# The order of VectorE's keys, SyncE's tail copies, the first ELU step and the bonus row in a kernel of linear attention and two feed-forward stages

**Profiler page.** How to read it: one execution, slowest core, us unless ns; L and a number is a source line. 1 busy time by engine, 2 the same in 40 slices (tenths; PEclk the granted TensorE clock), 3 DMA queues, 4 the chain that set the end, 5 groups by cost and what they waited for, 6 DMA issues and landing times.

```text
span 707.8 us, 14591 instructions
## 1 busy us (share of the span) xinstructions
PE 695.5 (98%) x5755; PEld 595.0 (84%) x5755; DVE 337.2 (48%) x795; ACT 173.2 (24%) x304; POOL 198.6 (28%) x250
## 2 busy tenths in 40 slices
PE   8799999999999999999999999999999999999998
PEld 5699999999998888888888888888788888788886
DVE  7876776767421323141313152332565455645454
ACT  1231111111142111331111321213342324422232
POOL 8878555555353000350001520003500004400000
PEclk9999999999999999999999999999999999999999
DMA  8956554444253000130000320001400002001011
GB/s 231 254 158 183 154 139 117 114 111 117 68 177 103 1 0 0 59 119 0 0 0 0 96 82 0 0 0 44 133 1 0 0 0 67 22 1 44 4 40 44
DMA packets 26398, 47.53 MB, mean 67 GB/s; under 512 B 4160, under 2 KB 15728, under 8 KB 26224
## 3 DMA queue, kind: packets, MB, share of 16 engines
q1 hardware_dynamic: 26064, 46.70, 22.2%
q10 hardware_dynamic: 288, 0.20, 0.1%
HBM read 43.31 MB, written 2.38 MB: 65 GB/s over the span
## 4 chain that ended last, share of the span: by engine, by line
PE 88%; DVE 5%; DMA 2%; SPq 2%; POOL 1%; issue 1%; ACT 1%; ACTq 0%; POOLq 0%; DVEq 0%
PE psW L823 10%; PE psW L824 9%; PE psW L825 9%; PE psH L823 8%; PE psH L824 8%; PE psH L825 8%; PE psA L824 6%; PE psA L825 6%; PE psA L823 6%; PE psY L824 4%; PE psY L825 4%; PE psY L823 4%; PE psA L853 3%; PE psY L886 2%; PE psY L903 1%; DMA arena<-in_r_t 1%
## 5 line engine op out<-in xcount | busy, mean ns | idle before, releaser
L410 POOL TENSOR_TENSOR w_lo<-raw,w_hi 128x768 fp32r<-128x768 f32 x48 | 90.5, 1896 | 349.5 <-ACT w_hi L712 349.1
L823 PE MATMUL psW<-h_hi,w_hi 128*128 128x512 f32 (+1 forms) x384 | 136.7, 356 | 2.0 <-DVE h_lo L681 1.9
L825 PE MATMUL psW<-h_hi,w_lo 128*128 128x512 f32 (+1 forms) x384 | 134.0, 349 | 0.0
L824 PE MATMUL psW<-h_lo,w_hi 128*128 128x512 f32 (+1 forms) x384 | 134.0, 349 | 0.0
L823 PE MATMUL psH<-x,w_hi 128*128 (+1 forms) x324 | 111.0, 343 | 2.2 <-DMA x<-x 2.1
L825 PE MATMUL psH<-x,w_lo 128*128 (+1 forms) x324 | 110.8, 342 | 0.0
L824 PE MATMUL psH<-x,w_hi 128*128 (+1 forms) x324 | 110.8, 342 | 0.0
L823 PEld LDWEIGHTS psW<-h_hi,w_hi 128*128 128x128 f32 x384 | 72.4, 189 | 14.4 <-issue 2.9
L825 PEld LDWEIGHTS psW<-h_hi,w_lo 128*128 128x128 f32 x384 | 72.5, 189 | 9.4
L824 PEld LDWEIGHTS psW<-h_lo,w_hi 128*128 128x128 f32 x384 | 72.5, 189 | 9.2
L641 DVE SCALAR_TENSOR_TENSOR h_lo<-psA,h_hi 128x512 fp32r<-128x512 f32 x36 | 24.9, 691 | 102.1 <-ACT h_hi L734 102.1
(11 more groups left out here) (110 smaller groups left out, 992.3 us busy)
## 6 DMA issues: line engine op xcount, KB each, us to landing
raw<-in_w_units SPq DMA_DIRECT2D x48, 384.0 KB, 3.0
arena<-in_rows SPq DMA_DIRECT2D x20, 288.0 KB, 2.8
arena<-in_v_l SPq DMA_DIRECT2D x20, 240.0 KB, 3.7
arena<-p_scratch SPq DMA_DIRECT2D x1, 2304.0 KB, 10.3
out<-acc SPq DMA_DIRECT2D x9, 256.0 KB, 2.1
arena<-in_k_t SPq DMA_DIRECT2D x20, 112.0 KB, 2.5
arena<-in_r_t SPq DMA_DIRECT2D x20, 112.0 KB, 3.5
arena<-in_rows SPq DMA_DIRECT2D x40, 48.0 KB, 2.7
```

Source lines behind the costliest of these rows:

```text
L410: nc.gpsimd.tensor_tensor(w_lo[:, f, :], raw[:, f % RAW, :], w_hi[:, f, :].bitcast(F32), ALU.subtract).then_inc(w_done, 1)
L823: pe.matmul(o, a_hi, b_hi, start=start, stop=False, skip_group_check=True)
L824: pe.matmul(o, a_hi, b_lo, start=False, stop=False, skip_group_check=True)
L825: return pe.matmul(o, a_lo, b_hi, start=False, stop=stop, skip_group_check=True)
```

**Old kernel.**

| | before |
|---|---|
| time, median of 3 | 708.22 us (708.19 to 712.35) |
| the profiled execution | 709.6 us, its span 707.8 us |
| TensorE busy | 695.5 us, 98% |
| VectorE busy | 337.2 us, 48% |
| ScalarE busy | 173.2 us, 24% |
| GpSimd busy | 198.6 us, 28% |
| granted TensorE clock | 1.0 in every stretch |

**Computes.**

```python
def attn(r, k, v, w, u):                     # B,H,S,D = 2,8,768,48
    state = zeros(B, H, D, D)
    for t in range(S):
        cur = (u * k[:, :, t]) outer v[:, :, t]
        y[:, :, t] = r[:, :, t] @ (state + cur)
        state = w[:, None] * state + k[:, :, t] outer v[:, :, t]
def moe(x, probs, w1, w2):                   # 1536 tokens, 384 wide, 4 experts, 1024 hidden
    p = probs / (probs.sum(-1, keepdims=True) + 1e-09)
    return sum(p[:, e:e+1] * (relu(x @ w1[e]) @ w2[e]) for e in range(4))
def ffn(x, w_in, w_out):                     # 2048 hidden
    h = x @ w_in
    g = where(h > 0, h, exp(min(h, 0)) - 1)
    return g @ w_out
out = ffn(moe(attn(r, k, v, w, u) as tokens x (H*D)))
```

**Patch.** VectorE makes the keys and queries of unit u + 2 at the end of its round instead of after the mask, and keys(1) before dots(0). The copies of the first tails go from ScalarE's queue to SyncE's, in two groups: those of the second head after one evacuation, those of the first head after three; load_nat(5) and the fourth weight unit follow them. At the last tile of the last expert the three gated sums are first multiplied out of psW into three buffers, one is added, and the other two are added within ELU's first step. The bonus row is loaded as one row and broadcast to 128 partitions by a TensorE matmul with ones and a ScalarE copy. A split unit's halves signal the end of their copies one by one. The warm-up matmuls ahead of scores(0) are put elsewhere.

```diff
...
         pr2 = acc[0:DP, free:free + GP * CH].rearrange("p (g t) -> p g t", g=GP)
         gateT = acc[0:E * (TOK // P), free + GP * CH:free + GP * CH + P]
 
+        un_row = pb0[0:1, 2 * VL:2 * VL + GP * D2]
+        ones = pb0[0:1, 2 * VL + GP * D2:2 * VL + GP * D2 + P]
+
         psH2 = [ps(f"psH{i}") for i in range(2)]
         psA = [ps(f"psA{i}") for i in range(2)]
         psW2 = [ps(f"psW{i}") for i in range(2)]
...
 
         w_in = sem("w_in")
         un_in = sem("un_in")
+        ones_done = sem("ones_done")
+        un_mm = sem("un_mm")
+        un_done = sem("un_done")
         ident_got = sem("ident_got")
         lmask_got = sem("lmask_got")
         dp_in = sem("dp_in")
...
             split = u % GP == GP - 1
             return [slice(0, D), slice(HP, DP)] if split else [slice(0, DP)]
 
+        def copied(u, i):
+
+            return u + u // GP + i + 1
+
         def x_unit(k, u, rows):
 
             t, qq = divmod(u, GP)
             return x3[rows, k, :] if qq == 0 else x[rows, k, qq - 1, t * TW:(t + 1) * TW]
 
-        def tails(t):
+        def tails(t, heads=(0, 1)):
 
             part = HP - D
             return [(x[HP * hd + D:HP * (hd + 1), :, g, t * TW:(t + 1) * TW].bitcast(F32),
                      x3[HP * hd + part * g:HP * hd + part * (g + 1), :, :].bitcast(F32))
-                    for hd in range(2) for g in range(KT)]
+                    for hd in heads for g in range(KT)]
 
         def y_unit(rows):
             return psY[rows, 0:TW]
...
 
             sp.dma_start(wc[:, :], w_t).then_inc(w_in, 16)
             load_rk(0)
-            sp.dma_start(un[:, :, :].rearrange("p i d -> p (i d)"), u_row.broadcast_to([P, GP * D2])).then_inc(
-                un_in, 16)
+            sp.dma_start(un_row, u_row).then_inc(un_in, 16)
             load_nat(0)
             sp.dma_start(ident[:, :], ident_in).then_inc(ident_got, 16)
             load_rk(1)
...
             load_rk(4)
             load_nat(4)
             load_vl(3)
+            sp.wait_ge(xlo_done, 1)
+            for to, rows in tails(0, (1,)):
+                sp.dma_start(to, rows).then_inc(moved, 16)
             load_weights(2)
+            load_rk(5)
+            sp.wait_ge(xlo_done, GP - 1)
+            for to, rows in tails(0, (0,)):
+                sp.dma_start(to, rows).then_inc(moved, 16)
+            load_nat(5)
             load_weights(3)
-            load_rk(5)
-            load_nat(5)
             load_vl(4)
             load_vl(5)
             load_rk(EARLY)
...
                 for p in range(0, P, SC):
                     nc.gpsimd.memset(nat[b][p:p + HS, K_BEFORE:, :], 0.0).then_inc(padded, 1)
             wait(pool, padded, 2 * EARLY + 1)
-            wait(pool, un_in, 16)
+            wait(pool, un_done, 1)
             products(0)
             wait(pool, table, TABLES)
             queries_for_states(0)
...
                     ins.then_inc(st_done, 1)
 
             def evacuate(u):
-                dve.wait_ge(xhi_done, u + 1)
-                for rows in heads_of(u):
+                for i, rows in enumerate(heads_of(u)):
+                    dve.wait_ge(xhi_done, copied(u, i))
                     ins = nc.vector.tensor_tensor(x_unit(1, u, rows), y_unit(rows), x_unit(0, u, rows).bitcast(F32),
                                                   ALU.subtract)
                 ins.then_inc(xlo_done, 1)
...
                 nc.vector.tensor_tensor(to[:, 2, :], psW2[1][:, 0:TW], p, ALU.mult).then_inc(w0_free, 1)
 
             nc.vector.memset(am[:, :, :], 0.0).then_inc(warm, 1)
+            nc.vector.memset(ones, 1.0).then_inc(ones_done, 1)
             nc.vector.memset(vv[:, :, :, :, :, D:HP].rearrange("p b a c h d -> p (b a c h) d"), 0.0).then_inc(padded, 1)
             link(nc.vector.memset(pw[:, :, 0:1], 1.0))
             dve.wait_ge(w_in, 16)
...
             dve.wait_ge(pr_done, 2)
             keys(0)
             queries(0)
+            keys(1)
             dots(0)
-            keys(1)
             queries(1)
             for u in range(LAG):
                 if u:
...
                 t, r = divmod(u - LAG - 1, GP)
                 if t >= 0 and r == GP - 1:
                     sums(t)
-                if u + 2 < NU:
-                    keys(u + 2)
-                    queries(u + 2)
                 if j < JS:
                     low_step(j)
                 if u < NU:
...
                     low_step(j + 1)
                 if u + 1 < NU:
                     dots(u + 1)
+                if u + 2 < NU:
+                    keys(u + 2)
+                    queries(u + 2)
             dve.wait_ge(w0_free, 2 * TG)
             dve.sem_inc(w_free, KT)
 
+            def gate_out(G, i, o, to):
+                v = NT * (G - 1) + i
+                dve.wait_ge(w_mm, KT * v + o + 1)
+                nc.vector.tensor_tensor(to, psW[o][:, 0:TT], pb[:, ds(TOK * (G - 1) + TT * i, TT)],
+                                        ALU.mult).then_inc(w_free, 1)
+
+            def add_out(G, i, o, gated_out):
+                v = NT * (G - 1) + i
+                dve.wait_ge(w_free, KT * v + (KT + o + 1))
+                a = accT[:, ds(i, 1), o, :].rearrange("p i t -> p (i t)")
+                nc.vector.tensor_tensor(a, a, gated_out, ALU.add).then_inc(acc_done, 1)
+
             def relu_tile(G, i, after=None):
                 t = NT * G + i + T_LEAD
-                v = NT * (G - 1) + i
                 for f in range(U8):
                     dve.wait_ge(hhi_done, U8 * t + f + 1)
                     nc.vector.scalar_tensor_tensor(
...
                     if after and f == 4:
                         after()
                 dve.wait_ge(pb_in, 16)
+                if isinstance(G, int) and i == NT - 1:
+                    return
                 for o in range(KT):
-                    dve.wait_ge(w_mm, KT * v + o + 1)
-                    nc.vector.tensor_tensor(gated[:, o % 2, :], psW[o][:, 0:TT],
-                                            pb[:, ds(TOK * (G - 1) + TT * i, TT)],
-                                            ALU.mult).then_inc(w_free, 1)
-                    dve.wait_ge(w_free, KT * v + (KT + o + 1))
-                    a = accT[:, ds(i, 1), o, :].rearrange("p i t -> p (i t)")
-                    nc.vector.tensor_tensor(a, a, gated[:, o % 2, :], ALU.add).then_inc(acc_done, 1)
+                    gate_out(G, i, o, gated[:, o % 2, :])
+                    add_out(G, i, o, gated[:, o % 2, :])
 
             def split_sum(t):
                 dve.wait_ge(x2hi_done, t + 1)
...
                     relu_tile(G, i)
             for i in range(NT):
                 relu_tile(E - 1, i, (lambda: split_sum(i - 1)) if i else None)
-
-            def elu_tile(G, t, after=None):
+            last = [gated[:, 0, :], gated[:, 1, :], neg[:, 1, :]]
+            for o in range(KT):
+                gate_out(E - 1, NT - 1, o, last[o])
+            add_out(E - 1, NT - 1, 2, last[2])
+
+            def elu_tile(G, t, after=None, rest=None):
                 e = NT * (G - E)
                 for f in range(U8):
                     n = U8 * t + (U8 * e + f + 1)
...
                     nc.vector.scalar_tensor_tensor(out=elu[:, s, :], in0=psH[f % RING][:, 0:TT], scalar=0.0,
                                                    in1=neg[:, s, :], op0=ALU.max,
                                                    op1=ALU.add).then_inc(elu_done, 1)
+                    if rest and f == 0:
+                        rest(0)
                     dve.wait_ge(hhi_done, U8 * t + (U8 * (NT * G + T_LEAD) + f + 1))
                     nc.vector.tensor_tensor(h_lo[:, f % RING, :], elu[:, s, :], h_hi[:, f % RING, :].bitcast(F32),
                                             ALU.subtract).then_inc(hlo_done, 1)
+                    if rest and f == 0:
+                        rest(1)
                     if after and f == 4:
                         after()
                 for o in range(KT):
...
                     else:
                         nc.vector.tensor_tensor(a, a, psW[o][:, 0:TT], ALU.add).then_inc(w_free, 1)
 
-            elu_tile(E, 0, lambda: split_sum(NT - 1))
+            elu_tile(E, 0, lambda: split_sum(NT - 1), lambda o: add_out(E - 1, NT - 1, o, last[o]))
             with dve.Fori(1, NT) as t:
                 elu_tile(E, t)
             for G in range(E + 1, G_ALL):
...
                 if u % GP == 0 and u:
                     act.wait_ge(moved, MOVES * (u // GP))
                 for rows in heads_of(u):
-                    ins = nc.scalar.copy(x_unit(0, u, rows), y_unit(rows))
-                ins.then_inc(xhi_done, 1)
+                    nc.scalar.copy(x_unit(0, u, rows), y_unit(rows)).then_inc(xhi_done, 1)
 
             def high_part(G, f):
                 act.wait_ge(raw_in[f % RAW], 16 * (2 * G + f // RAW + 1))
...
                 act.wait_ge(acc_done, KT * (NT * (E - 2) + t + 1))
                 nc.scalar.copy(x2_tile(0, t), sum_tile(t)).then_inc(x2hi_done, 1)
 
```

(20 more changed lines are left out.)

**After the run.** Run time went down by 0.98%.

The changed kernel takes 701.65 us (median of 6, 701.42 to 703.13) against 708.23 us before (median of 6, 706.12 to 712.35): the ratio is 0.9902 with a 95% interval of 0.9875 to 0.993. The forecast was 702.1 us, 698.5 to 706.0.

The account below looks back on a forecast made before the run. TensorE was taken to bound nearly the whole span at full granted clock. Gains of 1.0 (start), 1.6 (tails), 2.2 (loop) and 1.3 us (ELU boundary) sum to 6.1, so 708.2 becomes about 702.1 us, range 698.5 to 706.0.

Parts of the forecast that it names:

- the four terms: The only places to win, where TensorE waits or is paced by another engine; counted together at 6.1 us.
- the start: Before the first mask: keys(1) move into VectorE's idle time ahead of dots(0), and the bonus load is shorter; 1.0 us.
- the tails: First expert step: TensorE's 2.1 us wait for the copies x to x shrinks, the last evacuation still ending it; 1.6 us.
- the loop: With keys last, VectorE's waits for the next unit's queries no longer delay the state update and carried product; about 2.2 us.
- the ELU boundary: TensorE's 1.9 us wait behind the gated sums shrinks as two of three additions move behind ELU's first step; 1.3 us.
- its way to be slower: SyncE's wait for the third unit's evacuation delays weights and rows, so TensorE waits in the first expert's steps; about 712 us.

**Why the prediction was right.**

The time came out at 701.65 us against 702.1 us forecast, but not by the four terms as counted, and one cause was not in the sum. Between the first trace of the kernel before and that of the changed kernel, 8.0 us apart, the start gave 0.12 us for the 1.0 counted, the tails 1.04 for 1.6, the loop 3.62 for 2.2 and the ELU boundary 1.8 for 1.3, and 1.43 us came where nothing was counted. The directions and the largest term were right; that the sum of 6.1 us came so near the measured 6.6 is in part luck, since the misses cancel.

**The main cause is that VectorE's keys and queries come last in its round.** In the old place they stood ahead of the state update, and where their load was late enough, TensorE's carried product (a unit's queries times the state of the units before it) waited for the update. With the keys alone put back into the changed kernel it took 710.65 us, slower than the kernel before (ratio 1.0025, 1.0009 to 1.0041); VectorE waited 26.9 us for the loads, and in the trace the eighteen units from the scores of unit 5 to those of unit 23 took 146.18 us, of which some 2.6 go to a fall of the clock after one such wait. With the keys last they took 140.50 to 140.52 us in all four kernels that had them last. The prediction counted 2.2 us for this; the stretch was 144.12 us in one trace of the kernel before, 142.45 us in another, and 141.90 us in one with only idle products added, so the term measures 1.4 to 3.6 us from one execution to the next, and the 2.2 lie inside. The mechanism was as forecast: the wait of 3.52 us for the load is gone, and the carried product of the same unit fell from 1.28 to 0.61 us. Which unit loses varies: in the second trace of the kernel before that product took 0.61 us too, and two later ones took 1.19 and 1.18.

**The parts are not a sum.** The keys moved alone, in the kernel before, gave a ratio of 0.9953, about half of the gain; the whole change gave 0.9902; the change without the keys 1.0025. SyncE's new list holds unit 6's query load back from 24.42 to some 33 us, since it first issues the tails' copies and stands for the third evacuation. The prediction named just this stand of SyncE as its way to be slower, at about 712 us, through the weights and the rows; with the keys in the old place the kernel did take 710.65 us, through the queries' load. With the keys last VectorE no longer waits for any query load in the loop.

**The clock was missing from the forecast.** The prediction took TensorE to be at the full granted clock throughout, from one trace. The first trace of the kernel before is the exception: in 17 of 19 executions on one chip, and in all 10 of another session, its mean granted clock was 0.993 to 0.998. A second trace shows why: after TensorE stood 2.13 us for the tails' copies, its granted clock was 0.50, half of full speed, for some 3 us. In the kernel before with the keys last alone the half clock lasted some 6 us after a wait of 2.27 us. What that costs is read from the start of the first expert step to the scores of unit 5, the same work in every run: 5.03 and 4.99 us at full clock (kernel before, first trace, and changed kernel), 6.28 and 7.65 us in these two traces. In the changed kernel 1.11 us of waiting are left there and the clock stays 1.0. Filling the wait with idle products in the kernel before made it 1.7 us faster (ratio 0.9974, 0.9961 to 0.9986), at a mean clock of 0.999 to 1.0. The clock is not all that spreads the times of the kernel before: its two executions at 1.0 in the session of 19 took 708.66 and 708.79 us, inside the range of the others. The Trainium skill, "TensorE: Matmul & The Clock Gate", section "Part 1: The HAM clock gate", says that the throttled state is the default and activity releases it, on a window that runs free of the program. The traces fit this, without testing it: nearly the same wait, 2.08 and 2.13 us, left the clock at 1.0 once and halved it once.

**The tails.** Counted were 1.6 us, with the last evacuation still ending the wait. That holds: the step starts 0.1 us after that evacuation's end. The wait itself fell only from 2.08 to 1.11 us, about 1.0 us. With the first tails' copies and SyncE's list put back the changed kernel took 704.88 us (ratio to before 0.9937, against 0.9902 for the whole change), 2.5 to 3.2 us more, though in its trace the wait grew by half a microsecond only: there 2.75 us more went by from the step's start to unit 5's scores, mostly at half clock. That the clock is the whole of it is not shown, since one of its four executions had a mean clock of 1.0 and took 705.54 us.

**The start is the term that failed.** Counted was 1.0 us, for VectorE's keys of unit 1 made before its products for unit 0 (dots(0)); 0.12 us came by unit 2's scores, which is less than the 0.36 us between the four traces that have the old start. The step that broke is the aside that the bonus row "must now pass TensorE and ScalarE ahead of the tables": it was seen and not priced. ScalarE waits 4.26 us for the row, VectorE's first keys start at 7.24 us instead of 4.69, and dots(0) at 10.21 instead of 9.43, so the 1.07 us that the early keys(1) win are nearly spent. With the row broadcast by DMA again and the keys(1) still early the first mask came 1.03 us sooner and the kernel took 700.96 us: this part of the change loses 0.7 us by the medians, 1.1 by the ratios (0.9887 against 0.9902, whose intervals overlap).

**The ELU boundary**, where two of three additions moved behind ELU's first step, was counted at 1.3 us. TensorE's wait fell from 1.9 to 0.4 us, and the stretch from unit 23's scores to the end fell from 523.9 or 524.0 us in the four traces with the old sums to 522.2 us in the four with the new: 1.8 us. No run undid this part by itself.

**What stays open.** 1.43 us of the difference between the first trace of the kernel before and that of the changed kernel lie between the scores of unit 2 and those of unit 4. The kernel before has a stop of 0.95 us there in the middle of a run of products, put down to issue. Stops of that kind, of 0.5 to 1.6 us, stand in all five traces in which SyncE issues its loads without the new stand, and in none of the three with it. One of the five is the changed kernel with the first tails' copies and SyncE's list put back: its stop is 0.63 us, and these two units take 10.86 us instead of 10.11. So the order of the list and the copies decides whether such a stop stands there. In the stretch from 20 to 30 us the DMA engines are 99 to 106% busy in the five (by the profile's count) and 53 to 63% in the three; whether that is what stops TensorE, no run tested.

**What to carry to other kernels.**

Work on a shared in-order engine that may wait for a load belongs behind the work that the bottleneck engine waits for soon, even where the total is unchanged; then the loads may also come later, which made room for moving others forward. Price a short wait of TensorE by the granted clock of the microseconds behind it as well as by its length, and read the clock of several executions before taking it as full. A shorter transfer is no gain if its data then take a longer way in front of work that was not waiting for it.

**What the runs showed of the hardware that was not expected.**

Waits of TensorE of 1.59 to 2.27 us, one each, were followed by some 3 to 7 us at a granted clock of 0.50 in four traces; waits of 1.11 to 1.22 us at the first expert step were not, in three, and one of 2.08 us there was not either. At half clock the matmuls of 256 columns start 0.21 us apart, at full clock 0.12 us.
